# A convolution and two MLPs in one kernel: block 0 in two halves of 256 tokens, new orders, and GpSimd's loop steps without waits on VectorE

## What was changed

Block 0 is worked in halves of 256 tokens from its taps to its last `down2`. VectorE computes the seven products of half A alone, GpSimd those of half B. A step `up1 n`, `gate n` or `value n` of block 0 now puts two chunks of 256 tokens side by side into one bank: `up1` 0 to 7 are half A with all 16 chunks, 8 to 15 half B. The norm runs once for each half. The first pieces of `w_in` have 256 columns in place of 512; pieces, x rows and down weights are loaded in another order. Block 1's taps are transposed into `dn1[:, 0]` and `dn2[:, 1]` in place of the two banks of `dn2`. All openings, loop programs and bank tables are new; the loop program of `up1` is one block ahead of the old numbering. In the loop four waits of GpSimd on VectorE are gone, and in the opening all of that kind.

```diff
@@ openings, loop programs and bank tables: all new; the loop of GpSimd and the head of TensorE's opening @@
 POOL_PROGRAM = program("""
-add 6 1, less 0 0, norm 0 0, mul 0 0, mul 1 0, mul 2 0, add 1 0, mul 3 0, add 2 0, mul 4 0, add 3 0, mul 5 0, rms 0 2,
-add 4 0, mul 6 0, add 5 0,
+add 6 1, rms 0 2, less 0 0, norm 0 0, mul 0 0, mul 1 0, add 1 0, mul 2 0, mul 3 0, add 2 0, mul 4 0, add 3 0,
+mul 5 0, add 4 0, mul 6 0, add 5 0,
 """)
 PE_OPENING = opening("""
-up1 0 0, up1 1 0, up1 2 0, up1 3 0, up1 4 0 < up1 0 0, up1 5 0 < up1 1 0, up1 6 0 < up1 4 0, tap 0 1,
+up1 0 0 0, up1 1 0 1, half 0 0, up1 2 0 2, up1 3 0 3, half 1 0, up1 4 0 0 < up1 0 0, up1 5 0 1 < up1 1 0,
+up1 6 0 2 < up1 2 0, half 2 0, up1 7 0 3 < up1 3 0, half 3 0, half 4 0, half 5 0, half 6 0, up1 8 0 0 < up1 4 0,
+down1 0 0, down1 1 0, up1 9 0 1 < up1 5 0, up1 10 0 2 < up1 6 0, down1 2 0, down1 3 0, down1 4 0,
...
-EARLY, LATE = 4 * P, 10 * P
+EARLY, LATE = 2 * P, 8 * P
...
@@ while_reading_psum (GpSimd) @@
                 if isinstance(blk, int) and blk < OPENED:
                     if (name, n, blk) in PSUM_READ_BEHIND:
                         step, number, of = PSUM_READ_BEHIND[name, n, blk]
                         done, often = STEP[step]
                         pool.wait_ge(done, of * often + number + 1)
-                elif (name, n) == ("mul", 2):
-                    wait(pool, qy_ready, (blk - 2) * 8 + 7)
-                elif (name, n) == ("add", 2):
-                    wait(pool, py_ready, (blk - 2) * 8 + 8)
-                elif (name, n) == ("add", 3):
-                    wait(pool, qy_ready, (blk - 1) * 8 + 1)
-                elif (name, n) == ("add", 4):
-                    wait(pool, act_ready, (blk - 1) * 8 + 2)
@@ products of block 0 @@
+        def half_product(eng, tile, half, k):
+            rows, taps = rows_of(k), taps_of(k, 0)
+            a = slice(half * 2 * H, (half + 1) * 2 * H)
+            eng.tensor_tensor(tile[:, 0:2 * DA].rearrange("p (a g) -> p a g", g=GA), rows[:, a, 0:GA], taps[:, a, 0:GA],
+                              ALU.mult)
+            return eng.tensor_tensor(tile[:, 2 * DA:H_ROW].rearrange("p (a g) -> p a g", g=G - GA), rows[:, a, GA:G],
+                                     taps[:, a, GA:G], ALU.mult)
+            def second_half_product(_, n):          # GpSimd
+                if n == 0:
+                    pool.wait_ge(tap0, K)
+                    pool.wait_ge(own_b, 16)
+                half_product(pool, FIRST_B[n], 1, K - 1 - n).then_inc(tap0_b, 1)
...
@@ the upper and lower layers of block 0 (TensorE) @@
+            def half_first_layer(name, n, m, ah, al, bh, bl, m_ah, m_al, m_b, half):
+                t = half_tokens(half)
+                for e in range(2):
+                    f = slice((m + e) * P, (m + e + 1) * P)
+                    o = bank_of(name, 0, n)[:, e * HALF:(e + 1) * HALF]
+                    pe.matmul(o, ah[:, f], m_ah[:, t], start=e == 0, stop=False, skip_group_check=True)
+                    pe.matmul(o, ah[:, f], m_al[:, t], start=False, stop=False, skip_group_check=True)
+                    pe.matmul(o, al[:, f], m_ah[:, t], start=False, stop=False, skip_group_check=True)
+                    pe.matmul(o, bh[:, f], m_b[:, t], start=False, stop=False, skip_group_check=True)
+                    done = pe.matmul(o, bl[:, f], m_b[:, t], start=False, stop=True, skip_group_check=True)
+                return done
+            def half_second_layer(banks, acts, w, m, half, first, last):
+                for e in range(2):
+                    for j in range(2):
+                        done = pe.matmul(banks[:, half, j * D:(j + 1) * D], acts[:, e * HALF + j * P:e * HALF + (j + 1) * P],
+                                         w[:, m + e, :], start=first and (e, j) == (0, 0), stop=last and e == 1,
+                                         skip_group_check=True)
+                return done
+            def second_half_flip(_, n):
+                pe.wait_ge(tap0_b, n + 1)
+                half_flip(1, FIRST_B[n], n == 0, n == K - 1)
@@ first tap products, before the first layer @@
-            for n in range(3):
+            for n in range(5):
                 pe.wait_ge(tap0, n + 1)
-                flip_and_add(0, FIRST[n], n == 0, False)
-            for k in (3, 5):
-                pe.wait_ge(sum0, (k - 1) // 2)
-                flip_and_add(0, FIRST[k], False, k == 5)
+                half_flip(0, FIRST_A[n], n == 0, False)
+            pe.wait_ge(sum0, 1)
+            half_flip(0, FIRST_A[5], False, True)
```

More of the change, by code:

```diff
@@ L17 @@
 SLOTS = T // P
+HALF = T // 2
+H_ROW = 2 * 192
 H, K = 8, 7
@@ L38, in opening @@
             step, _, behind = entry.partition("<")
-            name, n, blk = step.split()
-            steps.append((name, int(n), int(blk), behind.split()))
-    return [(name, n, blk, (w[0], int(w[1]), int(w[2])) if w else None) for name, n, blk, w in steps]
+            name, n, blk, *at = step.split()
+            steps.append((name, int(n), int(blk), behind.split(), int(at[0]) if at else None))
+    return [(name, n, blk, (w[0], int(w[1]), int(w[2])) if w else None, at) for name, n, blk, w, at in steps]
@@ L55 @@
+value 6 2, down2 5 2, value 7 2, value 8 2, gate 9 2, up1 8 0, down2 6 2, gate 10 2, down2 7 2, up1 9 0,
+value 9 2, down1 0 0, up1 10 0, value 10 2, up1 11 0, gate 11 2, down1 1 0, down1 2 0, value 11 2, xnx 0 1,
+down2 8 2, down2 9 2, xnx 1 1, up1 12 0, down2 10 2, down2 11 2, up1 13 0, down1 3 0, up1 14 0, down1 4 0,
+gate 0 1, down1 5 0, down1 6 0, value 0 1, gate 1 1, value 1 1, up1 15 0, down1 7 0, gate 2 1, value 2 1,
+gate 3 1,
 """)
 ACT_PROGRAM = program("""
-square 4 2, x_high 1 1, square 5 2, abs 6 2, silu 0 3, silu 1 3, abs 7 2, silu 2 3, silu 3 3, exp 0 0,
@@ L88 @@
[L88 to L92, removed]
@@ new lines @@
+up1 11 0 3 < up1 7 0, up1 12 0 0 < up1 8 0, down1 5 0, up1 13 0 1 < up1 9 0, down1 6 0, down1 7 0,
+up1 14 0 2 < up1 10 0, up1 15 0 3 < up1 11 0, xnx 0 0 0 < up1 12 0, tap 0 1, tap 1 1, tap 2 1, tap 3 1, tap 4 1,
+tap 5 1, tap 6 1, gate 0 0 1 < up1 13 0, gate 1 0 2 < up1 14 0, value 0 0 0 < xnx 0 0, gate 2 0 3 < up1 15 0,
+down1 8 0, up1 0 1 1 < gate 0 0, up1 1 1 2 < gate 1 0, up1 2 1 3 < gate 2 0, down1 9 0, down1 10 0, down1 11 0,
+up1 3 1 1 < up1 0 1, gate 3 0 0 < value 0 0, up1 4 1 2 < up1 1 1, up1 5 1 3 < up1 2 1, down2 0 0, down1 12 0,
@@ new lines @@
+value 1 0 1 < up1 3 1, down1 13 0, value 2 0 0 < gate 3 0, up1 6 1 2 < up1 4 1, down1 14 0, gate 4 0 1 < value 1 0,
+down1 15 0, up1 7 1 3 < up1 5 1, value 3 0 0 < value 2 0, up1 8 1 1 < gate 4 0, down2 1 0, down2 2 0,
+value 4 0 2 < up1 6 1, down2 3 0, xnx 1 0 3 < up1 7 1, up1 9 1 0 < value 3 0, up1 10 1 2 < value 4 0, down1 0 1,
+value 5 0 1 < up1 8 1, gate 5 0 3 < xnx 1 0, down1 1 1, gate 6 0 0 < up1 9 1, down1 2 1, up1 11 1 3 < gate 5 0,
+up1 12 1 2 < up1 10 1, value 6 0 1 < value 5 0, down1 3 1, down2 4 0, up1 13 1 0 < gate 6 0, down1 4 1,
@@ new lines @@
+gate 7 0 1 < value 6 0, up1 14 1 3 < up1 11 1, up1 15 1 1 < gate 7 0, value 7 0 2 < up1 12 1, down2 5 0, down1 5 1,
+xpose 0 2 0 < up1 13 1, xpose 1 2 2 < value 7 0, down1 6 1, down1 7 1, gate 8 0 3 < up1 14 1, gate 9 0 0 < xpose 0 2,
+down2 6 0, up1 0 2 2 < xpose 1 2, up1 1 2 3 < gate 8 0, down1 8 1, value 8 0 0 < gate 9 0, down1 9 1, down2 7 0,
+up1 2 2 1 < up1 15 1, up1 3 2 2 < up1 0 2, down1 10 1, up1 4 2 3 < up1 1 2, down2 8 0, value 9 0 0 < value 8 0,
+gate 10 0 1 < up1 2 2, down1 11 1, down1 12 1, up1 5 2 2 < up1 3 2, down2 9 0, gate 11 0 1 < gate 10 0,
@@ new lines @@
+value 10 0 0 < value 9 0, value 11 0 3 < up1 4 2, up1 6 2 1 < gate 11 0, down1 13 1, down1 14 1, down1 15 1,
+up1 7 2 2 < up1 5 2, up1 8 2 0 < value 10 0, up1 9 2 3 < value 11 0, down2 10 0, xnx 0 1 1 < up1 6 2, down2 11 0,
+down1 0 2, xnx 1 1 2 < up1 7 2, down1 1 2, down1 2 2, up1 10 2 0 < up1 8 2, gate 0 1 1 < xnx 0 1,
+gate 1 1 2 < xnx 1 1, value 0 1 3 < up1 9 2, down1 3 2, up1 11 2 1 < gate 0 1, value 1 1 0 < up1 10 2,
+up1 12 2 3 < value 0 1, up1 13 2 2 < gate 1 1, up1 14 2 0 < value 1 1, down1 4 2, down1 5 2, down2 0 1,
@@ new lines @@
+up1 15 2 1 < up1 11 2, xpose 0 3 3 < up1 12 2, down2 1 1, down1 6 2, gate 2 1 2 < up1 13 2, down1 7 2,
+value 2 1 3 < xpose 0 3, gate 3 1 0 < up1 14 2, gate 4 1 2 < gate 2 1, down2 2 1, value 3 1 3 < value 2 1,
+xpose 1 3 0 < gate 3 1, down1 8 2, value 4 1 1 < up1 15 2, gate 5 1 3 < value 3 1, down2 3 1, up1 0 3 2 < gate 4 1,
+down1 9 2, up1 1 3 0 < xpose 1 3, down1 10 2, up1 2 3 1 < value 4 1, up1 3 3 2 < up1 0 3, up1 4 3 3 < gate 5 1,
+gate 6 1 0 < up1 1 3, down1 11 2, up1 5 3 0 < gate 6 1, down1 12 2, down2 4 1, gate 7 1 1 < up1 2 3,
@@ new lines @@
+value 5 1 2 < up1 3 3, down1 13 2, up1 6 3 3 < up1 4 3, value 6 1 1 < gate 7 1, up1 7 3 2 < value 5 1,
+value 7 1 1 < value 6 1, down2 5 1, down1 14 2, down1 15 2, down2 6 1, gate 8 1 0 < up1 5 3, value 8 1 1 < value 7 1,
+down2 7 1, up1 8 3 3 < up1 6 3, gate 9 1 2 < up1 7 3, down1 0 3, gate 10 1 0 < gate 8 1, up1 9 3 2 < gate 9 1,
```

(182 more changed lines are left out.)

295 lines of the change are left out of this document (151 added, 144 removed), and 3 rows, old and new, of the table BEFORE.

## The program it belongs to

```
# x: 2 x 4096 x 192, weight_gen: 2 x 4096 x 8 heads x 7 taps
w   = softmax(weight_gen, over the 7 taps)
out = einsum('bshk,bskhg->bshg', w, the 7 rows x[s-6..s], zeros ahead of s = 0)   # per head, 24 columns

# first MLP, on 8192 tokens x 192, w_in 192 x 2048, w_out 2048 x 192
h = x @ w_in
P = a[0] + a[1]*h + a[2]*h**2 + a[3]*h**3
Q = 1 + |b[0]|*|h| + |b[1]|*h**2
x = (P / (Q + 1e-6)) @ w_out

# second MLP, w_gate and w_val 192 x 1536, w_out 1536 x 192
xn = x / sqrt(mean(x*x) + 1e-6) * rms_g
y  = (silu(xn @ w_gate) * (xn @ w_val)) @ w_out
```

## Baseline

| | before |
|---|---|
| median of 3 runs | 1401.46 us |
| span of the profiled execution | 1397.9 us |
| TensorE busy | 1366.4 us (98%) |
| VectorE busy | 1167.2 us (83%) |
| ScalarE busy | 1083.6 us (78%) |
| GpSimd busy | 393.2 us (28%) |
| chain that ended last | TensorE 91%, VectorE 6% |

### Profiler output for the unedited kernel

One profiled execution on the slowest core, in us unless ns is written; L12 is line 12 of the kernel. 1 busy time (PEld: TensorE's weight loads), 2 busy tenths in 40 slices (PEclk: granted clock), 3 DMA queues, 4 the chain that ended last, 5 costly groups with the idle time before them and its releaser, 6 DMA issues.

```text
span 1397.9 us, 20754 instructions
## 1 busy us (share of the span) xinstructions
PE 1366.4 (98%) x7134; PEld 1230.5 (88%) x7134; DVE 1167.2 (83%) x1563; ACT 1083.6 (78%) x1487; POOL 393.2 (28%) x294
## 2 busy tenths in 40 slices
PE   7878999999999999999999999999999999999999
PEld 6867898898989989989899998989998999998988
DVE  8999979889888888889788888988889888888622
ACT  5987878887787977878897787888778797787521
POOL 3544152413233240423314133240423324000000
PEclk8999999999999999999999999999999999999999
DMA  8400000000100000000000100000000000000000
GB/s 215 110 0 33 1 32 13 32 12 1 43 1 31 11 31 11 0 31 11 31 11 0 43 0 31 11 31 11 0 31 11 31 11 1 12 1 0 12 12 12
DMA packets 13186, 32.40 MB, mean 23 GB/s; under 512 B 1630, under 2 KB 7644, under 8 KB 13144
## 3 DMA queue, kind: packets, MB, share of 16 engines
q1 hardware_dynamic: 12408, 31.65, 7.4%
q10 hardware_dynamic: 736, 0.20, 0.1%
HBM read 25.55 MB, written 6.29 MB: 23 GB/s over the span
## 4 chain that ended last, share of the span: by engine, by line
PE 91%; DVE 6%; ACT 1%; DMA 1%; issue 1%; SPq 0%; POOL 0%; POOLq 0%; ACTq 0%
PE dn L930 40%; PE bank L919 10%; PE bank L920 10%; PE bank L921 10%; PE bank L924 10%; PE bank L925 10%; PE bank L940 1%; DVE num L834 1%; DVE num L847 1%; DVE num L831 1%; DVE num L853 1%; DVE den L832 1%; DVE den L842 1%; DMA num<-in_moe_w_in_dram 1%; PE bank L943 0%
## 5 line engine op out<-in xcount | busy, mean ns | idle before, releaser
L930 PE MATMUL dn<-dn_w,num 128*128 128x192 f32 x2048 | 376.9, 329 | 7.8 <-DVE num L853 7.8
L930 PEld LDWEIGHTS dn<-dn_w,num 128*128 128x128 f32 x2048 | 342.8, 192 | 14.0 <-DVE num L853 8.7
L677 ACT ACTIVATE den<-bank,coef 128x512 f32<-128x512 f32 x256 | 175.7, 686 | 164.5 <-PE bank L925 155.7
L930 PE MATMUL dn<-dn_w,glu 128*128 128x192 f32 x1536 | 279.6, 326 | 0.0
L930 PEld LDWEIGHTS dn<-dn_w,glu 128*128 128x128 f32 x1536 | 255.1, 190 | 4.2
L831 DVE TENSOR_TENSOR num<-num,bank 128x512 f32<-128x512 f32 x256 | 175.0, 683 | 86.4 <-ACT num L679 85.0
L847 DVE SCALAR_TENSOR_TENSOR num<-num,coef,seed 128x1024 f32<-128x1024 f32 x128 | 165.6, 1294 | 49.5 <-ACT seed L700 49.1
L679 ACT ACTIVATE num<-bank,coef 128x512 f32<-128x512 f32 x256 | 199.8, 780 | 0.0
L882 DVE TENSOR_TENSOR glu<-glu,bank 128x512 f32<-128x512 f32 x192 | 131.1, 683 | 75.4 <-PE bank L925 73.7
L617 POOL TENSOR_TENSOR conv<-conv,prod 128x768 f32<-128x768 f32 x70 | 128.3, 1833 | 220.0 <-DVE den L842 101.3
L834 DVE SCALAR_TENSOR_TENSOR num<-num,coef,bank 128x512 f32<-128x512 f32 x256 | 190.1, 743 | 0.0
(11 more groups left out here) (152 smaller groups left out, 2010.7 us busy)
## 6 DMA issues: line engine op xcount, KB each, us to landing
x_in<-in_x_dram SPq DMA_DIRECT2D x14, 960.0 KB
out_dram<-y_out SPq DMA_DIRECT2D x15, 384.0 KB, 2.3
w_blk<-in_weight_gen_dram SPq DMA_DIRECT2D x14, 112.0 KB, 2.0
dn_w<-in_moe_w_out_dram SPq DMA_DIRECT2D x1, 1536.0 KB, 18.4
dn_w<-in_moe_w_out_dram SPq DMA_DIRECT2D x1, 1152.0 KB, 19.6
num<-in_moe_w_in_dram SPq DMA_DIRECT2D x2, 384.0 KB
num<-in_moe_w_in_dram SPq DMA_DIRECT2D x4, 192.0 KB
x_in<-in_x_dram SPq DMA_DIRECT2D x1, 768.0 KB
```

Of the source, the lines that this page charges most:

```text
L677: act.activation(chunk(den, c % 8), h, ACT.Abs, scale=B_RAW[:, 1:2])
L930: done = pe.matmul(banks[:, j // 2, j % 2 * D:(j % 2 + 1) * D], acts[:, j * P:(j + 1) * P], w, start=first and j % 2 == 0, stop=last, skip ...
```

## Forecast, written ahead of the run

TensorE was taken to bound the kernel, full in the loop, so gains had to come from the opening: 4 + 9 + 4 + 5 less 3, 19 us, less 5 us of new loop waits, net 14 us: 1388 us, range 1373 to 1402.

## On the chip

The kernel now needs 1.9% more time.

The changed kernel takes 1428.09 us (1425.4 to 1429.36, 4 runs) against 1401.64 us before (1399.73 to 1401.93, 4 runs). The ratio is 1.0188, 95% interval 1.0174 to 1.0202: slower by 1.9%, outside the range of the forecast and on the other side. All runs compared here, and in the experiments, are fast ones.

A forecast was written before the change was run, and what follows sets the result against it.

The forecast's parts named there:

- 19 us gained in the opening: Opening: gains of 4, 9, 4 and 5 us, less 3 us for more matmuls and weight loads, claimed as 19 us.
- 5 us lost in the loop: Loop: GpSimd's steps meet VectorE's that read SBUF alone, allowed 5 us of new TensorE waits over twelve blocks.
- six such meetings a block: Loop: six meetings of GpSimd with VectorE's SBUF-only steps per block, giving VectorE 5 us more work.
- I allow 5 us of new waits over the twelve looped blocks: Loop: VectorE's extra work fits, but for its rigid order and few banks 5 us of new waits are allowed.
- 71 us a block of 82: Loop: VectorE's load per block, from 793 of 920 us busy, taken to leave room for 5 us more.
- The sentence on the slower side: Loop: meetings hit steps TensorE waits for, eating the 19 us and leaving 1405 us; chance of slower 0.17.
- 2 us in each of eleven blocks: Loop, slower case: the delay to TensorE per block when meetings hit the steps for which it waits.
- start it about 4 us earlier: Opening: half-size products and fewer columns ahead of TensorE's first layer start that layer about 4 us earlier.
- 9 us off TensorE's waits up to 110 us: Opening: 9 of 17.8 us of TensorE's waits for VectorE (10.8 us banks, 7.0 us activations) go away.
- 4 were forecast: From 100 to 200 us: 4 of the 6.8 us of TensorE's idle time go away.
- The clock term: Opening: 5 us of clock lost in TensorE's gaps is won back.
- The term against: Opening: about 3 us lost to twice the matmuls and weight loads in block 0's upper layers and more tap matmuls.

The follow-up runs named there:

- the run with narrow taps: The changed kernel with GpSimd's products and sums in the loop (blocks 4 to 15) on 8 columns in place of 768: 1396.68 us, ratio 0.9969 to the kernel before.

## Afterwards

### Why the prediction was wrong

The prediction summed up two effects: 19 us gained in the opening, and 5 us lost in the loop because GpSimd's steps would meet VectorE's steps that read SBUF alone. It gave 1388 us, with faster at 0.76; measured were 1428.09 us.

**The main cause: the meetings in the loop.** The change took away four waits that had held GpSimd's steps in the loop behind chosen steps of VectorE, and laid out all orders anew. GpSimd's products and sums then overlapped VectorE's steps with two inputs in SBUF (`qy`, `py`, `newton`), one stood until the other was over, and TensorE, which was full before, had to wait for the result. The changed kernel with GpSimd's products and sums of the loop cut to 8 columns, all orders and waits kept, took 1396.68 us, 31.4 us less than the changed kernel and 0.3% less than the kernel before. The same cut in the kernel before changed nothing (1401.55 against 1400.92 us). So the meetings cost about 31 us, on VectorE's side and on GpSimd's together, and the rest of the change was a gain of about 4 us. In the profiled executions the 29.1 us split up into 11 blocks of 2.0 us each (85.49 against 83.49 us) and 7.4 us in the first looped block (92.0 against 84.6 us).

**The size of the contention was right.** The prediction took 5 us more of VectorE's time per block from one step of 2.13 in place of 1.22 us; measured were 5.2 us, with means of 1.51, 1.44 and 1.42 us in place of 1.22, 1.21 and 1.28 us, and 20 steps over 1.5 us in each of the three kinds from 400 to 1300 us, about six a block. The prediction took "six such meetings a block" without a source, so that the count fits is in part luck.

**The step that failed** is the one from there to TensorE: "that fits, but its order is rigid and the banks few, so I allow 5 us of new waits over the twelve looped blocks". The mean load did fit, with VectorE busy for 830 of 920 us, about 77 us of a block (the prediction's "71 us a block of 82" leaves out the 5 us, and the period before was 83.15 us). But the 5.2 us do not spread over the 83 us of a block. They fall within the burst of about 27 us in which GpSimd works off its 14 products and sums, as 0.5 to 1.4 us at a time, directly ahead of steps that free a bank or that ScalarE waits for before it splits the next x rows. TensorE had no reserve: in the kernel before it ran full at full clock, so each delay that reached it was lost for good. Two waits a block did: the list of waits has 16.1 us for eleven blocks, 1.5 us a block, and from start to start of its matmuls TensorE lost 0.96 us at the first of the two. The mis-sized term is thus the new waits, 5 us forecast, about 29 us measured as the difference to the run with narrow taps. The sentence on the slower side had the mechanism and the per-block size, "2 us in each of eleven blocks", measured 2.0 us; it lacked the 7.4 us of the first looped block, it set against them the full 19 us of the opening, and it got a chance of only 0.17.

**Which way the delay takes.** The late tap sums were a rival, since the same meetings stretch GpSimd's burst, from about 22 us, added up from the durations of its steps alone, to 26.7 us in a later block. With TensorE's transposes in the loop reading a constant tile, so that they wait for no sum, the changed kernel took 1421.83 us, and the period stayed at 85.5 us. So the late sums cost 6.0 us once, in the first looped block, where TensorE had waited 4.8 us for them, and nothing in the later ones; there it is VectorE's own lengthening. At the undisturbed durations the sums of the first looped block, begun at 285.3 us, would have ended at about 307.5 us (an estimate), ahead of the 308.35 us from which TensorE waited.

**How much the waits did alone.** The kernel before without the four waits took 1414.3 against 1400.92 us: VectorE's steps got longer by 5.8 us a block in sum, and TensorE lost 0.95 us a block. The new order loses 2.0 us by 5.2 us. In the old order dropping the waits thus costs 13.4 us; that the rest of the 31 us comes from where the new order puts the burst, and what stands behind it, is argued from the trace and not shown by a run. Whether waits in the new order would win the loss back was not tried either. There is less room for them: the last sum of a block ended 21.4 us before TensorE's transposes of it in the kernel before, and 0.4 us before them in the changed one.

**The opening gained less than forecast.** With narrow taps in the loop the kernel is 4.2 us faster than the kernel before by the medians, and 1.4 us by the two profiled executions (1396.5 against 1397.9 us). The new loop order itself takes 11 x 0.34 = 3.7 us and 1.4 us more in the first looped block (84.6 against 83.2 us). That leaves 6.5 to 9 us won outside the loop, against the 19 us forecast. Even with the loop at the forecast 5 us, the gain would thus have been 1.5 to 4 us and not 14. One term was "start it about 4 us earlier": the first layer starts at 15.78 us in place of 17.73 us, 2 us. The half products were in time (their transposes were over at 10.9 us), but ScalarE's split of x stands behind its third piece of weights, which waited for its transfer (columns: start, duration, engine and line):

```profile
12.94 0.84 ACT L725 ACTIVATE up_ah<-num 128x768 fp32r<-128x768 f32 x1 [3.58 <-DMA num<-in_moe_w_in_dram]
13.69 0.36 ACT L731 ACTIVATE x_ah<-dn 128x256 fp32r<-128x256 f32 x1
...
15.78 0.55 PE L1084 MATMUL bank<-x_ah,up_ah 128*128 128x256 f32 x1 [4.85 <-DVE x_b L903]
```

The next term was 9 us off TensorE's waits up to 110 us, 10.8 us for banks behind VectorE's `horner` and 7.0 us for finished activations. These two kinds fell to 0.7 and 2.5 us, but others took their place, 3.9 and 1.7 us for weights that GpSimd splits and 6.9 us for `x_b`:

```profile
PE bank L1084 <- DVE x_b L903: 6.9, 2, 4.9
PE bank L1084 <- POOL up_bl L613: 3.9, 1, 3.9
PE dn L1095 <- DVE num L955: 2.5, 2, 1.4
...
PE bank L1084 <- DVE num L936: 0.7, 1, 0.7
```

TensorE's idle time in the first 100 us therefore fell only from 21.9 to 20.3 us, with more matmuls in it. From 100 to 200 us it fell by 5.2 us where 4 were forecast. The clock term was 5 us: the granted clock rose from 0.97 to 1.00 between 100 and 200 us, but in the first 100 us only from 0.90 to 0.91, which by TensorE's busy time there is about 3.4 us (an estimate). The term against, 3 us for more and smaller matmuls, was about right: 400 matmuls of 256 columns at 0.12 us in place of 200 of 512 columns at 0.227 us are 2 to 3 us more at full clock (an estimate).

**The rule behind the meetings.** The VectorE step issued at 642.13 us, which reads two tensors in SBUF, ended 1.08 us after GpSimd's sum had ended at 643.70 us, in all 2.65 us in place of 1.22 us; steps with a PSUM operand kept their 0.68 and 0.74 us beside the same sums. The Trainium skill, "SBUF — State Buffer", section "Who interferes with whom", says that the read and write ports that VectorE and GpSimd share are an exclusive lock and the only such contention among the engines. The same page of the Trainium skill says in the section "SBUF: two separate sides" that an operation of VectorE with two SBUF inputs contends for it with an operation of GpSimd that reads SBUF, and that the one that starts later is blocked for the other's whole instruction. The trace agrees.

### What to carry to other kernels

When the engine that bounds a loop runs full, a few microseconds of new work on another engine are not judged by that engine's spare time but by which of its steps they fall in front of: take one period of the trace, mark the steps that free a buffer, and ask what a delay of one whole instruction ahead of each does. A wait that keeps two engines off a shared port can be worth more than it costs the engine that waits: four waits on GpSimd, which was busy for 28% of the time, saved 13.4 us in the kernel before. And when an order is laid out anew, what the old one kept apart has to be kept apart again.

### What the runs showed of the hardware

- In a meeting both sides can lose. GpSimd's sums of 768 columns rose from a mean of 1.83 to 2.22 us, its products from 1.55 to 1.69 us, and its last sums of 512 and 256 columns from 1.28 and 0.74 to 2.07 and 1.72 us.
- The two engines take turns. From 651.6 to 657.4 us five steps, of VectorE, GpSimd, VectorE, GpSimd and VectorE, overlapped in pairs: each of the two following ones of VectorE ended 1.1 us after the end of the GpSimd step before it, and GpSimd's sum of 512 columns 1.1 us after VectorE's.
- From 400 to 1300 us a VectorE step took up to 2.65 us in place of 1.22 us in the new order, and 2.88 us in place of 1.21 us in the old one without its waits.
- The price of smaller matmuls was small. In the opening, at a granted clock of 1.00 (25 to 26 us), those of 256 columns start 0.12 us apart, and in the loop those of 512 columns 0.23 us, so that twice the number took hardly more time. At a granted clock of 0.50 (23 to 24.4 us) those of 256 columns started 0.21 us apart.
